# Router logits of the first chunk moved from TensorE to VectorE, with loads, stores and fills moved around them

**Profiler page.** One profiled execution on the slowest core, in us unless ns is written; L12 is line 12 of the kernel. 1 busy time (PEld: TensorE's weight loads), 2 busy tenths in 40 slices (PEclk: granted clock), 3 DMA queues, 4 the chain that ended last, 5 costly groups with the idle time before them and its releaser, 6 DMA issues.

```text
span 984.7 us, 15681 instructions
## 1 busy us (share of the span) xinstructions
PE 970.9 (99%) x6028; PEld 896.5 (91%) x6028; DVE 509.4 (52%) x1348; ACT 327.0 (33%) x562; POOL 177.6 (18%) x162
## 2 busy tenths in 40 slices
PE   8999999999999999999999999999999999999996
PEld 7999989999999999998998989898898989898994
DVE  4655431419639629639635486537272735446320
ACT  1432431521521431431334354334342424334220
POOL 3774400021030020020020420111101020111102
PEclk9999999999999999999999999999999999999999
DMA  9999790195486470470347368374716446451403
GB/s 309 324 336 355 261 386 1 74 373 164 171 291 179 161 276 0 143 290 5 132 157 237 108 119 224 107 227 100 184 26 175 100 119 160 109 136 23 116 11 42
DMA packets 87615, 165.25 MB, mean 168 GB/s; under 512 B 12840, under 2 KB 49064, under 8 KB 81152
## 3 DMA queue, kind: packets, MB, share of 16 engines
q1 hardware_dynamic: 70816, 124.76, 38.5%
q0 software_dynamic: 10896, 28.95, 12.9%
q10 hardware_dynamic: 5840, 10.68, 3.1%
HBM read 127.30 MB, written 49.75 MB: 180 GB/s over the span
## 4 chain that ended last, share of the span: by engine, by line
PE 97%; DMA 1%; DVE 0%; issue 0%; POOLq 0%; ACT 0%; DVEq 0%
PE bank L586 30%; PE bank L588 30%; PE bank L587 30%; PE bank L599 2%; PE bank L650 2%; PE bank L639 1%; DMA result<-y_out,idx 1%; PE bank L622 1%; PE bank L597 1%; PE bank L772 1%; PE bank L673 0%; DMA powers_sb<-powers 0%; PE bank L665 0%; DVE probs L1152 0%; PE bank L643 0%
## 5 line engine op out<-in xcount | busy, mean ns | idle before, releaser
L586 PE MATMUL bank<-x_hi,wb_sb 128*128 128x384 f32 x432 | 145.3, 336 | 0.0
L588 PE MATMUL bank<-x_hi,wb_sb 128*128 128x384 f32 x432 | 144.4, 334 | 0.0
L587 PE MATMUL bank<-x_lo,wb_sb 128*128 128x384 f32 x432 | 144.3, 334 | 0.0
L1638 POOL DMA_INDIRECT result<-y_out,idx x40 | 62.4, 1561 | 358.2 <-ACT y_out L1052 242.9
L1612 POOL DMA_INDIRECT rows_scratch<-yt,slot_i x36 | 38.3, 1063 | 367.0 <-DVE slot_i L1284 256.3
L1152 DVE TENSOR_TENSOR h_raw<-bank,sig 128x384 f32<-128x384 f32 x64 | 35.6, 557 | 121.4 <-PE bank L588 121.1
L586 PE MATMUL bank<-xa_hi,w_hi 128*128 128x384 f32 x256 | 85.8, 335 | 0.0
L588 PE MATMUL bank<-xa_hi,w_lo 128*128 128x384 f32 x256 | 85.6, 334 | 0.0
L587 PE MATMUL bank<-xa_lo,w_hi 128*128 128x384 f32 x256 | 85.6, 334 | 0.0
L586 PE MATMUL bank<-wo_hi,h_hi 128*128 128x512 f32 x216 | 85.0, 394 | 0.0
L588 PE MATMUL bank<-wo_hi,h_lo 128*128 128x512 f32 x216 | 84.2, 390 | 0.0
(11 more groups left out here) (176 smaller groups left out, 2190.8 us busy)
## 6 DMA issues: line engine op xcount, KB each, us to landing
wb_sb<-w_split SPq DMA_DIRECT2D x32, 1024.0 KB, 4.9
w_in<-w SPq DMA_DIRECT2D x8, 2048.0 KB, 9.2
w_raw<-w SPq DMA_DIRECT2D x32, 512.0 KB, 6.6
w_split<-wb_sb SPq DMA_DIRECT2D x8, 1024.0 KB, 15.2
rows_scratch<-pads ACTq DMA_DIRECT2D x8, 774.0 KB, 7.1
xa_in<-rows_scratch SPq DMA_DIRECT2D x32, 192.0 KB, 5.8
result<-zeros POOLq DMA_DIRECT2D x1, 4864.0 KB, 23.8
qk_in<-qT SPq DMA_DIRECT2D x16, 288.0 KB, 4.3
```

The source lines that it names most:

```text
L586: pe.matmul(o, a_hi, b_hi, start=first, stop=False)
L587: pe.matmul(o, a_hi, b_lo, start=False, stop=False)
L588: return pe.matmul(o, a_lo, b_hi, start=False, stop=last)
L1638: pool.indirect_dma_start(out, bass.IndirectOffsetOnAxis(ap=idx[0:p, n:n + 1], axis=0), y_out[n % 3][0:p, :], None, compute_op=ALU.add,).t ...
```

**Starting point.**

| | us |
|---|---|
| time, median of 3 runs (lowest to highest) | 986.12 (985.81 to 987.07) |
| profiled execution, its own time | 986.51 |
| its span in the trace | 984.7 |
| TensorE matmuls busy | 970.9 (99%) |
| VectorE, ScalarE, GpSimd busy | 509.4, 327.0, 177.6 |
| DMA moved in the stretches 110 to 120, 120 to 130, 130 to 140 us | 314, 416, 422 GB/s |

**Task.**

```
ret = (scale * q @ k.T) * Dmat          # Dmat: decay gamma[h]**(i-j), i >= j
x = (ret @ v)  -> [2304 tokens, 512]
x = (sigmoid(x @ w_gate) * (x @ w_val)) @ w_out          # d_ff = 1536
logits = x @ r_gate
noisy = logits + log1p(exp(x @ r_noise)) * noise         # 8 experts
top2, weights = softmax over the two largest of noisy
out[t] = sum over the two experts e:  weight * relu(x[t] @ w1[e]) @ w2[e]
```

**Patch.** Chunk 0's logits are made by VectorE too, with the same dot products as those of chunks 1 to 4. So `wr_all` has to be there before chunk 1 begins, and blocks 4 to 11 are streamed from chunk 1 on instead of chunk 2. The stores of blocks 4 to 7 are issued by ScalarE during attention; the router's rows are turned and stored right after attention; the SyncE queue then holds w_out, the stores of blocks 8 to 11, `wr_all`, the streams of blocks 4 to 6, chunk 1's x, and block 7. The pads of `rows_scratch` move from ScalarE's queue during attention to GpSimd's queue after chunk 1's x has landed.

```diff
--- before.py
+++ after.py
@@ -482,25 +482,21 @@
                 sp.dma_start(wo_raw[:, 3 * k:3 * k + 3, :],
                              w_out[3 * P * k:3 * P * (k + 1), :].rearrange("(k p) f -> p k f", p=P)
                              ).then_inc(wo_in[k], 16)
-            for f in range(HELD, FB - 3):
-                store_block(f)
-            sp.wait_ge(val_ready, FB)
-            load_x(1)
-            for f in range(FB - 3, FB):
+            for f in range(HELD + RING_W, FB):
                 store_block(f)
             sp.wait_ge(split_stored, 16 * STREAMED)
             sp.wait_ge(wr_rows_stored, 16)
-            sp.wait_ge(val_ready, FB + HELD + RING_W)
+            sp.wait_ge(val_ready, HELD + RING_W)
             sp.dma_start(wr_all[:, :, :], r_rows.rearrange("(a e) d -> a e d", a=1).to_broadcast([P, 2 * E, D])
                          ).then_inc(wr_all_in, 16)
-            with sp.Fori(0, NCH - 2) as i:
+            with sp.Fori(0, NCH - 1) as i:
                 for f in range(HELD, HELD + RING_W):
-                    sp.wait_ge(val_ready, FB * i + FB + f + RING_W + 1)
+                    sp.wait_ge(val_ready, FB * i + f + RING_W + 1)
                     if f == HELD + RING_W - 1:
-                        load_x(i + 2)
+                        load_x(i + 1)
                     stream(f)
                 for f in range(HELD + RING_W, FB):
-                    sp.wait_ge(val_ready, FB * i + 2 * FB + f - RING_W + 1)
+                    sp.wait_ge(val_ready, FB * i + FB + f - RING_W + 1)
                     stream(f)
 
 
@@ -658,15 +654,13 @@
 
             def turn_y(c, j):
                 pe.wait_ge(y_copied, TJ * c + j + 1)
-                if not c and j == 0:
-                    pe.wait_ge(wr_rows_copied, 1)
-                pe.wait_ge(yT_copied, TJ * bool(c) + j)
+                pe.wait_ge(yT_copied, j)
                 for k in range(KB):
                     mm = pe.transpose(YT[:, P * k:P * k + P], yt[:, j, P * k:P * k + P], ident)
                 mm.then_inc(yT_ready, 1)
 
             def logits(c, j):
-                pe.wait_ge(yT_copied, TJ * bool(c) + j + 1)
+                pe.wait_ge(yT_copied, j + 1)
                 if j == 0:
                     pe.wait_ge(slot_ready, c)
                 for k in range(KB):
@@ -727,27 +721,22 @@
                 if slot:
                     (first_gate if slot[0] == "gate" else first_val)(slot[1])
 
-            def mlp(c, prev, turn=None, last=False):
-                streams = turn is not None
+            def mlp(c, prev, turn, last=False):
                 pe.wait_ge(x_lo_ready, c)
                 for f in range(FB):
-                    home = f + RING_W if streams and HELD <= f < HELD + RING_W else f
-                    if streams and f >= HELD:
+                    home = f + RING_W if HELD <= f < HELD + RING_W else f
+                    if f >= HELD:
                         pe.wait_ge(streamed[f % RING_W], 32 * turn + 16 * (f // RING_W))
                     pe.wait_ge(sig_ready, FB * prev + FB + f - 1)
                     gate(f, home)
                     pe.wait_ge(h_ready, FB * prev + FB + f - 1)
                     val(f, home)
-                    if not streams and f == 0:
-                        turn_y(prev, 2)
-                    if not streams and f == 1:
-                        logits(prev, 2)
-                    if f == (9 if streams else 6):
+                    if f == 9:
                         positions(prev)
                 output(c, last=last)
 
             def output(c, last=False, first=False):
-                on_pe = first or last
+                on_pe = last
                 for j in range(TJ):
                     t = slice(P * j, P * j + P)
                     if not (first and j == 0):
@@ -787,17 +776,16 @@
                 back(u)
                 half_of_first(SLOT_A.get(u))
                 half_of_first(SLOT_B.get(u))
-            for f in range(EARLY, FB):
-                first_gate(f)
-                first_val(f)
             pe.wait_ge(small_in[0], 16)
             pe.wait_ge(small_in[1], 16)
             pe.wait_ge(const_in["cst"], 16)
             turn_wr()
+            for f in range(EARLY, FB):
+                first_gate(f)
+                first_val(f)
             output(0, first=True)
-            mlp(1, 0)
-            with pe.Fori(0, NCH - 3) as i:
-                mlp(i + 2, i + 1, turn=i)
+            with pe.Fori(0, NCH - 2) as i:
+                mlp(i + 1, i, turn=i)
 
 
             FILL, YC = bank[0], bank[4:6]
@@ -851,7 +839,7 @@
                           ).then_inc(count_ready, 1)
 
             c = NCH - 1
-            mlp(c, c - 1, turn=NCH - 3, last=True)
+            mlp(c, c - 1, turn=NCH - 2, last=True)
             up(0, 0, 0, range(2))
             turn_y(c, 2)
             up(0, 0, 0, range(2, KB))
@@ -922,10 +910,10 @@
                 for i in range(2):
                     act.copy(weight(wa_sb, wb_sb, f, i), weight(wa_raw, wb_raw, f, 2 + i)).then_inc(weight_hi_ready, 1)
 
-            def prefill(e):
-                act.dma_start(rows[e * REGION:e * REGION + CH, :].rearrange("(n p) c -> p n c", p=P),
-                              pads.rearrange("p (a c) -> p a c", a=1).to_broadcast([P, TJ, ROW])
-                              ).then_inc(prefilled[e], 16)
+            def store_early(f):
+                act.wait_ge(weight_lo_ready, 2 * f + 2)
+                act.dma_start(w_split[f - HELD], wb_sb[:, f - 3, :, :, :].bitcast(F32).rearrange("p a k c -> p (a k c)")
+                              ).then_inc(split_stored, 16)
 
             def h_round(c, f):
                 act.wait_ge(h_ready, FB * c + f + 1)
@@ -944,10 +932,8 @@
                 act.dma_start(r_rows, yT[0:2 * E, :, :].rearrange("p k t -> p (k t)")).then_inc(wr_rows_stored, 16)
 
             def yT_copy(c, j):
-                if not c and j == 0:
-                    act.wait_ge(wr_rows_stored, 16)
-                act.wait_ge(logit_ready, TJ * bool(c) + j)
-                act.wait_ge(yT_ready, TJ * bool(c) + j + 1)
+                act.wait_ge(logit_ready, j)
+                act.wait_ge(yT_ready, j + 1)
                 act.copy(yT[:, :, :].rearrange("p k t -> p (k t)"), bank[6][:, :]).then_inc(yT_copied, 1)
 
             def router(c, step):
@@ -977,25 +963,21 @@
                 act.wait_ge(wo_in[k], 16)
                 act.copy(wo_hi[:, 3 * k:3 * k + 3, :], wo_raw[:, 3 * k:3 * k + 3, :]).then_inc(wo_hi_ready, 1)
 
-            def mlp(c, prev, first=False, last=False):
+            def mlp(c, prev, last=False):
                 for f in range(FB):
                     act.wait_ge(h_ready, FB * prev + FB + f - 1)
                     act.wait_ge(gate_ready, FB * c + f + 1)
                     act.activation(sig[f % 2][:, :], bank[f % 2][:, 0:CH], ACT.Sigmoid).then_inc(sig_ready, 1)
                     if f:
                         h_round(c, f - 1)
-                    if first and f == 0:
-                        yT_copy(prev, 2)
-                    if first and 3 <= f < 6:
-                        router(prev, f - 3)
-                    if not first and 6 <= f < 9:
+                    if 6 <= f < 9:
                         router(prev, f - 6)
                 h_round(c, FB - 1)
                 output(c, last=last)
 
-            def output(c, first=False, last=False):
+            def output(c, last=False):
                 y_copy(c, 0)
-                if first or last:
+                if last:
                     yT_copy(c, 0)
                 if not last:
                     x_round(c + 1)
@@ -1052,6 +1034,7 @@
                 act.activation(y_out[n % 3][0:p, :], bank[4 + n % 2][0:p, :], ACT.Copy, scale=wtab[0:p, n:n + 1]
                                ).then_inc(yc_copied, 1)
 
+            STORE_AFTER = {10: 4, 11: 5, 12: 6, 13: 7}
             ROUND_AFTER = {2: (0,), 3: (1, 2), 5: (3,), 6: (4,), 7: (5,), 8: (6,), 9: (7,), 10: (8,),
                            13: (9,), 14: (10,), 15: (11,)}
             act.dma_start(powers_sb[:, :, :].rearrange("h a t -> h (a t)"), powers).then_inc(const_in["powers"], 16)
@@ -1068,8 +1051,10 @@
                     first_sigmoid(SLOT_B[u][1])
                 for f in ROUND_AFTER.get(u, ()):
                     weight_round(f)
-                if u >= UNITS - E:
-                    prefill(u - (UNITS - E))
+                if u in STORE_AFTER:
+                    store_early(STORE_AFTER[u])
+            act.wait_ge(probs_ready, UNITS)
+            wr_rows_out()
             for f in range(EARLY, FB):
                 first_sigmoid(f)
                 if f == EARLY + 1:
@@ -1079,10 +1064,8 @@
                     wo_round(2)
             wo_round(3)
             h_round(0, FB - 1)
-            wr_rows_out()
-            output(0, first=True)
-            mlp(1, 0, first=True)
-            with act.Fori(1, NCH - 2) as c:
+            output(0)
+            with act.Fori(0, NCH - 2) as c:
                 mlp(c + 1, c)
```

(32 more changed lines are left out.)

**Estimate beforehand.** The prediction took TensorE to bound the kernel, busy 970.9 of 984.7 us. About 11 us lost to late x and dot products, against 4.0 gained, made some 7 us net: 993.0 us, range 985.5 to 998.0.

**Outcome.** The kernel now needs 1.7% more time.

The changed kernel takes 1002.69 us (median; 1002.36 to 1004.69), the kernel before 986.04 us beside it: a ratio of 1.0166, interval 1.0154 to 1.0178, 16.6 us slower. The profiled execution spans 1001.0 us against 984.7.

The account below looks back on a forecast made before the run.

Parts of the forecast that it names:

- The direction: Whole kernel: slower than before, chance 0.68; faster 0.23, within 0.2% 0.09.
- the main mechanism: Chunk 1: x queued late delays x_lo, then 28 VectorE dot products delay the first product, so TensorE loses about 11 us.
- The gain: TensorE's queue, chunk 0: three sets of transposes at 0.44 us and three of logits at 0.89 us removed, 4.0 us.
- The waits: Chunk 1: TensorE, starting at 153.8, needs the first product at 164.2; it comes near 176, losing about 11 us.
- the 24 to 28 estimated: SyncE's queue: 24 to 28 us from issue of the router rows to x_lo, unpaced, against 28.8 in before.
- ScalarE's stores were not on the path: ScalarE's stores were held to be off the path, so no gain or cost was counted for them.
- The strongest way to the other side: Stores land in attention, the queue drains faster, x lands before 143, nothing waits: 982.1 us; chance of faster 0.23.

**Why the prediction was wrong in size.**

The direction was right and the main mechanism too. The size was not: 993.0 us was forecast (985.5 to 998.0), 1002.7 was measured, because two costs were put at nothing.

**The main cause of the outcome.** Chunk 1's x stands in SyncE's queue behind w_out, four stores, a wait for all stores, the router rows and three streamed blocks. It landed so late that its rounding began at 160.78 us, 20.7 us after its issue. TensorE waited 6.8 us for x_lo, and since VectorE makes 28 dot products between x_lo and chunk 1's first product, it waited 5.4 us again two blocks later; with the slow matmuls behind them the two waits cost 16.7 us. With x issued ahead of the stores' wait and the router rows, and nothing else changed but the pads' place kept, the kernel took 986.1 us instead of 1002.7; in the traces 13.9 of the 16.2 us between the two lie behind attention, where the move acts.

**The gain.** Six sets of small matmuls out of TensorE's queue were priced at 4.0 us from the pitch of the matmuls around them. That price held. With x issued first and ScalarE's four stores left out, attention ended when it does in before, and with four of the six sets out of the way chunk 1 started 2.8 us earlier, priced at 2.7. This kernel took 982.5 us against 986.4 of before, although TensorE still waited 2.2 us in it.

**The waits.** The forecast was about 11 us for a late x and the dot products behind it; the two waits add up to 12.2. That the two are so close is in part luck, for the steps to it were each some us early, and cancelled: the queue started at 115.89 instead of 112.66, w_out and the stores ended at 137.96 instead of 131, so x_lo came at 162.3 instead of 157 and the first product at 181.1 instead of 176; but TensorE came to chunk 1 later too, at 157.2 instead of 153.8. Of the 7 us by which the stores ended late, 3.2 are the queue's later start; from there to their end it took 22.1 us and not 18.3. From the issue of the router rows to x_lo it took 24.3 us, inside the 24 to 28 estimated.

**What was left out, first: attention.** The prediction said that ScalarE's stores were not on the path. Their issue is not, but their 4 MB share the DMA engines with the loads of attention's last unit. In the stretch from 95 to 100 us the DMA engines moved 415 GB/s with the stores and 205 without; the last values landed 9.0 us after issue with the stores, 5.0 without. (In before the pads on ScalarE's queue filled the same stretch to 383 GB/s, and the values landed after 7.4 us without TensorE waiting; in the kernel with x issued first they landed after 8.3 and it waited 1.4 us, so the slack ended between 7.4 and 8.3.) So TensorE idled 2.3 us and then had half its clock, and attention ended 3.5 us later than before. With the four stores left out (and other copies read in their place) the changed kernel took 998.6 us, 4.1 us less; with x issued first in both, it took 982.5 without the stores and 986.1 with them, 3.6 us less, though only 1.8 in the two traces. The Trainium skill, "DMA: Bandwidth & Descriptors", section "Queues, rings and completion order", says that SyncE's and ScalarE's queues are rings on the same 16 DMA engines, and that each engine takes turns between the queues that have work. The landing times of 9.0 and 5.0 us agree with the sharing; how the turns are taken no run here shows.

**What was left out, second: the clock.** An idle TensorE was priced by its idle time alone. Behind the waits of 6.8 and 5.4 us the granted clock was 0.50 (1.2 GHz), the matmuls came every 0.32 us instead of 0.17, and that cost 1.6 and 2.9 us, 4.5 us together. With x issued first the two waits in chunk 1 shrink to one of 2.1 us, the granted clock stays at 1.00 and this cost is gone with them; it was not tried by itself. The Trainium skill, "TensorE: Matmul & The Clock Gate", section "Wait — 56ns, not 53.3ns?", gives N over 1.2 GHz (N being the columns) from matmul to matmul when the array is cold, by which 384 columns take an estimated 320 ns; the trace's 0.32 us agrees.

So the step that failed is the sum of costs, which held the two waits alone: 11 - 4.0 = 7 us, where the traces show 12.2 + 3.5 + 4.5 - 4.0 = 16.2. ScalarE's stores were held to be off the path, and cost 3.5 us in attention; the matmuls behind a wait were taken at their usual pace, and cost 4.5 us at half clock. The waits themselves were short by only 1.2.

The strongest way to the other side that the prediction named, a queue that drains so early that nothing waits, did not come about: w_out and the stores were done only at 137.96. The cure is order: x needs 0.8 MB and is wanted first, and the router rows and three blocks in front of it, 7.3 MB, are wanted later.

**What to carry to other kernels.**

When work moves to an engine that serves the bottleneck in program order, look for the last load that its queue waits for, and count what stands in front of that load: 7.3 MB ahead of a load of 0.8 MB cost 16.7 us of waits and slow matmuls, about four times the 4.0 us that the change saved. A transfer moved to an idle engine's queue is not free when another queue's loads are on the path at the time; compare landing times there. And price a new wait of the matrix engine with the slow matmuls that may follow it: here waits of 6.8 and 5.4 us had 1.6 and 2.9 us of them behind, a wait of 2.1 us none.

**What the runs showed of the hardware.**

The pairing of idle time and clock was not the same everywhere. Behind the wait of 2.3 us in attention of the changed kernel the granted clock fell to 0.50; behind the waits of 1.4 us in attention and 2.1 us in chunk 1, in the kernel with x issued first, it stayed at 1.00. What TensorE did before also differs between these places, so the runs do not say what decides.

With the same four stores, attention ended 3.5 us later than before in the profiled execution of the changed kernel (9.0 us to the last landing) and 1.2 us later in that of the kernel with x issued first (8.3 us): 0.7 us of landing made 2.3 us at the end of attention, 1.0 of it in TensorE's wait and the rest with the half clock behind it.
